# Attention feeding two feed-forward layers: feed-forward in parts of 256 tokens, begun after two blocks of attention

**Trace summary.** One profiled execution on the slowest core, in us unless ns is written; L12 is line 12 of the kernel. 1 busy time (PEld: TensorE's weight loads), 2 busy tenths in 40 slices (PEclk: granted clock), 3 DMA queues, 4 the chain that ended last, 5 costly groups with the idle time before them and its releaser, 6 DMA issues.

```text
span 932.7 us, 20476 instructions
## 1 busy us (share of the span) xinstructions
PE 900.8 (97%) x8784; PEld 875.6 (94%) x8784; DVE 532.5 (57%) x650; ACT 299.8 (32%) x515; POOL 233.0 (25%) x165
## 2 busy tenths in 40 slices
PE   4699999999999999999999899999999999999997
PEld 3599999999999999999999899999999999999997
DVE  7697968776786888587578543333333333332322
ACT  2343233223323222322344342332332332332322
POOL 4587633333343433333233210000000000000000
PEclk8799999999999999999999999999999999999999
DMA  6633211311211121210123200100200100100000
GB/s 227 197 125 109 97 47 47 106 55 47 81 57 47 47 81 47 80 69 1 69 69 121 100 2 2 68 1 1 68 2 1 69 1 1 70 1 1 35 1 35
DMA packets 21113, 53.27 MB, mean 57 GB/s; under 512 B 2336, under 2 KB 2336, under 8 KB 21024
## 3 DMA queue, kind: packets, MB, share of 16 engines
q1 hardware_dynamic: 21024, 51.98, 17.1%
HBM read 42.53 MB, written 9.44 MB: 56 GB/s over the span
## 4 chain that ended last, share of the span: by engine, by line
PE 93%; DVE 3%; issue 1%; ACT 0%; ACTq 0%; DVEq 0%
PE acc L552 44%; PE hid L536 41%; PE att L598 4%; PE att L575 3%; DVE g_lo L464 1%; PE att L585 1%; PE att L563 1%; DVE qk_in L401 0%; DVE x_lo L438 0%; DVE act_t L446 0%; DVE g_t L395 0%; ACT o_sb L339 0%; DVE score L409 0%; ACT act_v L300 0%; DVE state L424 0%
## 5 line engine op out<-in xcount | busy, mean ns | idle before, releaser
L552 PE MATMUL acc<-g_hi,wo_hi 128*128 128x256 f32 x1152 | 234.2, 285 | 5.9 <-DVE g_lo L464 5.9
L536 PE MATMUL hid<-x_hi,wi_hi 128*128 128x256 f32 x1152 | 226.1, 278 | 3.6 <-DVE x_lo L430 3.6
L552 PE MATMUL acc<-g_lo,wo_hi 128*128 128x256 f32 x1152 | 225.6, 277 | 0.0
L536 PE MATMUL hid<-x_hi,wi_lo 128*128 128x256 f32 x1152 | 225.3, 277 | 0.0
L552 PE MATMUL acc<-g_hi,wo_lo 128*128 128x256 f32 x1152 | 225.2, 277 | 0.0
L536 PE MATMUL hid<-x_lo,wi_hi 128*128 128x256 f32 x1152 | 225.0, 277 | 0.0
L457 DVE TENSOR_TENSOR g_f<-hid,act_v 128x512 f32<-128x512 f32 x96 | 66.4, 692 | 263.1 <-ACT act_v L303 263.1
L552 PEld LDWEIGHTS acc<-g_hi,wo_hi 128*128 128x128 f32 x1152 | 174.0, 189 | 16.0 <-DVE g_lo L464 8.8
L536 PEld LDWEIGHTS hid<-x_hi,wi_hi 128*128 128x128 f32 x1152 | 174.1, 188 | 4.5 <-issue 3.8
L552 PEld LDWEIGHTS acc<-g_hi,wo_lo 128*128 128x128 f32 x1152 | 174.5, 189 | 0.0
L552 PEld LDWEIGHTS acc<-g_lo,wo_hi 128*128 128x128 f32 x1152 | 174.4, 188 | 0.0
(11 more groups left out here) (45 smaller groups left out, 514.9 us busy)
## 6 DMA issues: line engine op xcount, KB each, us to landing
raw<-w_dram SPq DMA_DIRECT2D x32, 384.0 KB, 3.2
a_in<-alpha_dram SPq DMA_DIRECT2D x24, 258.5 KB, 3.8
qk_in<-k_dram SPq DMA_DIRECT2D x24, 256.0 KB, 2.8
qk_in<-q_dram SPq DMA_DIRECT2D x24, 256.0 KB, 2.7
v_in<-v_dram SPq DMA_DIRECT2D x24, 256.0 KB, 3.3
x_scratch<-o_sb SPq DMA_DIRECT2D x6, 768.0 KB, 4.8
qk_in<-x_scratch SPq DMA_DIRECT2D x6, 768.0 KB, 5.5
out_dram<-o_sb SPq DMA_DIRECT2D x6, 768.0 KB, 4.0
```

Source lines behind the costliest of these rows:

```text
L536: last = nc.tensor.matmul(hid[:, s % 2, part], wt[:, f, s * P:(s + 1) * P], x[:, T % 2, f, part], start=(f == 0 and n == 0 and part is HAL ...
L552: last = nc.tensor.matmul(acc[:, o, part], wt[:, s, o * P:(o + 1) * P], g[:, s % GB, part], start=(s == 0 and n == 0 and part is HALVES[0] ...
```

**Starting point.**

| what | value |
|---|---|
| measured time, median | 935.36 us |
| profiled execution, its own time / its span | 934.75 us / 932.7 us |
| PE busy | 900.8 us, 97% of the span, 8784 matmuls |
| DVE, ACT, POOL busy | 532.5, 299.8, 233.0 us |
| granted TensorE clock, whole span | 0.989 |
| granted clock in 0 to 20, 20 to 30, 30 to 50 us | 0.91, 0.66, 0.83 |
| DVE, gate: maximum (L446), product (L450) | 688 and 1369 ns each, 96 of each |
| DVE, scans (L382, L395), k times h (L401), one mask (L409) | 1221, 1990, 1427, 667 ns |
| PE, 18 matmuls of an up or a down product away from the attention | 2.04 us |
| POOL, g_lo (L265) and wi_lo (L146) | 1306 and 2009 ns each |

**Computes.**

```python
def _attn_ref(q, k, v, alpha):            # each (4, 8, 768, 48)
    for t in range(S):
        state = alpha[:, :, t, :, None] * state + np.einsum('bhd,bhe->bhde', k[:, :, t], v[:, :, t])
        y[:, :, t] = np.einsum('bhd,bhde->bhe', q[:, :, t], state)
    return y

def _moe_ref(x, w_in, w_out):             # 3072 tokens, 384 -> 2048 -> 384
    h = x @ w_in
    g = np.where(h >= 1, h, np.where(h <= -1, 0.0, (h + 1) ** 2 / 4))
    return g @ w_out

def _moe2_ref(x, w_in, w_out):
    h = x @ w_in
    g = np.maximum(0.01 * h, h)
    return g @ w_out

def reference(**kwargs):
    x = attn_out.transpose(0, 2, 1, 3).reshape(B * S, H * D)   # attn_out = _attn_ref(q, k, v, alpha)
    x = _moe_ref(x=x, **moe_kwargs)
    return _moe2_ref(x=x, **moe2_kwargs)
```

**Patch.** The tile of 512 tokens becomes a part of 256 tokens (two blocks), and a step takes 256 hidden features in place of 128, so that a step still has 18 matmuls up and 18 down, each of 256 columns, and there are 96 steps in each layer as before. Only blocks 0 and 1 are computed ahead of the first step; blocks 2 to 23 are woven into steps 0 to 87, behind the up product of a step. Block 1 uses the three banks of `acc` in place of those of `att`. ScalarE writes the first two states. The down product runs two steps behind up through the whole kernel, with no drain at the end of a part. The weights' low parts in the first part are made by GpSimd (down weights and the first two up pieces) and VectorE (the other up pieces), with six raw buffers in place of three. Outputs have two buffers and one copy for a part; the last part is copied and stored by bank. The maximum of the gate is written into `hid` itself. Long runs of removed lines, which stand in the kernel above, are left out below.

```diff
-TILES = CHUNKS
...
-PIECES = 8
-FP = NF // PIECES
-PW = KD * FP * P
-RAWS = 3
+PARTS = BLOCKS // 2
+PT = 2 * P
+STEPS = NF // 2
+LAYER = PARTS * STEPS
+PW = KD * 2 * P
+RAWS = 6
 LAG = 2
 GB = 4
-AHEAD = 6
-HALVES = (slice(0, TOK // 2), slice(TOK // 2, TOK))
+WI, WO = 0, 1
+ORDER = [(WI, 0), (WI, 1), (WI, 2), (WO, 0), (WI, 3), (WO, 1), (WI, 4), (WO, 2),
+         (WI, 5), (WO, 3), (WI, 6), (WO, 4), (WI, 7), (WO, 5), (WO, 6), (WO, 7)]
+PIECES = len(ORDER)
...
-        x_hi = sb("x_hi", [P, 2, KD, TOK], F32R)
-        x_lo = sb("x_lo", [P, 2, KD, TOK], F32R)
+        x_hi = sb("x_hi", [P, 2, KD, PT], F32R)
+        x_lo = sb("x_lo", [P, 2, KD, PT], F32R)
         act_v = sb("act_v", [P, 2, TOK])
-        act_t = sb("act_t", [P, TOK])
...
-        o_sb = sb("o_sb", [P, KD, TOK])
-        x2_in = qk_in[:, 0:KD * TOK].rearrange("p (k t) -> p k t", k=KD)
+        o_sb = sb("o_sb", [P, 2, KD, PT])
+        x2_in = qk_in[:, :].rearrange("p (r c) -> p r c", r=2)[:, :, 0:KD * PT]
...
+        def bank(n, j):
+            return acc[:, j, :] if n == 1 else att[:, j, :]
+
+        def before(n):
+            return n - 1 if n > 2 else 0
+
+        def x_count(part):
+            return 2 * (part + 1) if part < PARTS else BLOCKS + part - PARTS + 1
...
             load_alpha(0)
             load_k(0)
             load_q(0)
-            load_v(0)
             load_alpha(1)
-            load_weight(0)
             load_k(1)
             load_q(1)
+            load_v(0)
+            load_weight(0)
             load_v(1)
             load_weight(1)
+            load_alpha(2)
             load_weight(2)
...
+            load_k(2)
+            load_alpha(3)
+            load_weight(3)
+            load_q(2)
+            load_v(2)
+            load_weight(4)
+            load_weight(5)
+            load_k(3)
+            load_alpha(4)
+            load_q(3)
+            load_v(3)
+            for G in range(LAYER):
+                for m in (RAWS + 2 * G, RAWS + 2 * G + 1):
+                    if m < PIECES:
+                        load_weight(m)
+                n = (G + 15) // 4
+                if G % 4 == 1 and n < BLOCKS:
+                    load_k(n)
+                if G % 4 == 2 and n + 1 < BLOCKS:
+                    load_alpha(n + 1)
+                if G % 4 == 3 and n < BLOCKS:
+                    load_q(n)
+                    load_v(n)
+                if G % STEPS == 2 and G > STEPS:
+                    store_x2(G // STEPS - 1)
+                if LAYER - 2 * STEPS <= G < LAYER - 2 * STEPS + RAWS:
+                    load_weight(PIECES + G - LAYER + 2 * STEPS)
+                if G == LAYER - STEPS:
+                    load_x2(0)
                     load_x2(1)
-            store_x2(TILES - 1)
-            for u in range(TILES):
-                if 2 <= u + 1 < TILES:
-                    load_x2(u + 1)
+                for m in {2: (6,), 3: (7,), 4: (8,), 5: (9, 10), 6: (11, 12), 7: (13, 14)}.get(G - LAYER + STEPS, ()):
+                    load_weight(PIECES + m)
...
+            u = PARTS - 1
+            sp.wait_ge(act_copied, 1)
+            sp.dma_start(out[u][:, 0:PT], o_sb[:, u % 2, 0, :]).then_inc(out_stored[u % 2], 16)
+            sp.wait_ge(dve_copied, 1)
+            sp.dma_start(out[u][:, PT:2 * PT], o_sb[:, u % 2, 1, :]).then_inc(out_stored[u % 2], 16)
+            sp.wait_ge(act_copied, 2)
+            sp.dma_start(out[u][:, 2 * PT:3 * PT], o_sb[:, u % 2, 2, :]).then_inc(out_stored[u % 2], 16)
+            sp.wait_ge(out_stored[0], 16 * (PARTS // 2))
+            sp.wait_ge(out_stored[1], 16 * (PARTS // 2 + 2))
...
             gain_step(0)
...
+            gain_step(1)
+            split_lo(piece(0, WI, 0))
+            split_lo(piece(0, WI, 1))
+            gain_step(2)
+            for G in range(LAYER):
+                n = G // 4 + 2
+                if n + 1 < BLOCKS:
+                    if G % 4 == 1 and n + 1 >= B:
+                        decay_step(n + 1)
+                    if G % 4 == 2:
+                        gain_step(n + 1)
+                if G < STEPS:
+                    split_lo(piece(0, WO, G))
+                if G >= LAYER - STEPS + 3:
+                    split_lo(piece(1, WO, G - LAYER + STEPS - 3))
+                lo_step(G)
+            for j in range(STEPS - 3, STEPS):
+                split_lo(piece(1, WO, j))
...
+            def first_state_step(n):
+                act.wait_ge(kv_done, n + 1)
+                new = state[:, n]
+                kv = bank(n, 2)[:, 0:PAIRS * HEADW].rearrange("d (g e) -> d g e", g=PAIRS)
+                nc.scalar.activation(new[0:HALF, :, 0:32], kv[0:HALF, :, 0:32], ACT.Copy).then_inc(state_added, 1)
+                nc.scalar.activation(new[HALF:P, :, 32:64], kv[HALF:P, :, 0:32], ACT.Copy).then_inc(state_added, 1)
+                nc.scalar.activation(new[:, :, 64:96], kv[:, :, 32:64], ACT.Copy).then_inc(state_added, 1)
...
+            def out_step(part):
+                act.wait_ge(down_done, STEPS * (part + 1))
+                if 2 <= part < PARTS + 2:
+                    act.wait_ge(x2_stored[part % 2], 16 * (part // 2))
+                elif part >= PARTS + 2:
+                    act.wait_ge(out_stored[part % 2], 16 * ((part - PARTS) // 2))
+                nc.scalar.activation(o_sb[:, part % 2, :, :], acc[:, :, 0:PT],
+                                     ACT.Copy).then_inc(out_copied, 1)
...
             act.wait_ge(dve_consts, 4)
+            nc.scalar.activation(warm[:], half_bias[:], ACT.Copy)
+            act.wait_ge(pool_consts, 5)
             k_step(0)
...
+            split_hi(act, 0)
+            k_step(1)
+            split_hi(act, 1)
+            first_state_step(0)
+            x_step(0)
+            first_state_step(1)
+            x_step(1)
+            split_hi(act, 2)
+
+            for G in range(2 * LAYER):
+                part, j = divmod(G, STEPS)
+                n = G // 4 + 2
+                if j == 2 and part:
+                    out_step(part - 1)
+                v_step(G)
+                if G:
+                    hi_step(G - 1)
+                if G % 4 == 3 and n < BLOCKS:
+                    x_step(n)
+                if G % 4 == 0 and n < LAST:
+                    k_step(n)
+                if G < 6:
+                    split_hi(act, 3 + 2 * G)
+                    split_hi(act, 4 + 2 * G)
+                if G == 6:
+                    split_hi(act, PIECES - 1)
+                if 0 <= G - (LAYER - STEPS + 3) < STEPS:
+                    split_hi(act, piece(1, WO, G - (LAYER - STEPS + 3)))
+                if 0 <= G - (LAYER - STEPS) < STEPS:
+                    split_hi(act, piece(1, WI, G - (LAYER - STEPS)))
+                if j == 3 and PARTS <= part + 1 < 2 * PARTS:
+                    x2_step(part + 1)
+            hi_step(2 * LAYER - 1)
+            last = (2 * PARTS - 1) % 2
+            act.wait_ge(out_stored[last], 16 * (PARTS // 2 - 1))
+            act.wait_ge(last_down, 1)
+            nc.scalar.activation(o_sb[:, last, 0, :], acc[:, 0, 0:PT],
+                                 ACT.Copy).then_inc(act_copied, 1)
+            act.wait_ge(last_down, 3)
+            nc.scalar.activation(o_sb[:, last, 2, :], acc[:, 2, 0:PT], ACT.Copy).then_inc(act_copied, 1)
...
+            def gate_step(G):
+                dve.wait_ge(v_ready, G + 1)
+                nc.vector.tensor_tensor(hid[:, G % 2, :], hid[:, G % 2, :], act_v[:, G % 2, :],
+                                        ALU.max).then_inc(t_ready, 1)
+                dve.wait_ge(t_ready, G + 1)
+                if G >= 2:
+                    dve.wait_ge(g_lo_ready, G - 1)
+                nc.vector.scalar_tensor_tensor(g_f[:, G % 2, :], act_v[:, G % 2, :], 1.0, hid[:, G % 2, :],
+                                               ALU.min, ALU.mult).then_inc(g_ready, 1)
...
             scan_g(0)
             kh_step(0)
+            scan_h(1)
+            scan_g(1)
+            kh_step(1)
             dve.wait_ge(pool_consts, 5)
...
+            mask_step(0)
+            mask_step(1)
+            x_step(0)
+            scan_h(2)
+            x_step(1)
+            scan_g(2)
+            kh_step(2)
+
+            for G in range(LAYER):
+                n = G // 4 + 2
+                if G % 4 == 0:
+                    gate_step(G)
+                    if n + 1 < BLOCKS:
                         scan_h(n + 1)
-                    if s % 4 == 1:
-                        if n + 1 < BLOCKS:
-                            scan_g(n + 1)
+                if G % 4 == 1:
+                    gate_step(G)
+                    if n + 1 < BLOCKS:
+                        scan_g(n + 1)
+                    if n < BLOCKS:
                         mask_step(n)
-                    if s % 4 == 2:
-                        if n + 1 < BLOCKS:
-                            kh_step(n + 1)
-                        if n < LAST:
-                            add_step(n)
-                    if s % 4 == 3:
+                if G % 4 == 2:
```

(193 more changed lines are left out.)

310 lines of the change are left out of this document (80 added, 230 removed).

**Outcome.** The edit saved 2.9% of the run time.

The changed kernel takes 908.57 us (median of 4 runs, 906.4 to 908.78) against 935.18 us; the ratio is 0.9706, with a 95% interval of 0.9681 to 0.973. The profiled execution took 908.36 us, its span is 906.6 us. The prediction was 918 us, with a range of 911 to 927: the direction was right, and the time lies 2.4 us under the range.

The account below looks back on a forecast made before the run. The prediction took the two attention chains to hold the opening and TensorE to be full behind it; 935.4 - 21 + 8 - 5.9 - 2.5 + 4.5 = 918.5 us, forecast as 918 us, range 911 to 927.

Parts of the forecast that it names:

- The start of the first up product: Opening: the first up product waits for two blocks instead of four, at about 20 us, 21 us earlier.
- Two more blocks of attention woven into the steps: Woven steps: blocks 2 and 3 are now woven in too, which costs about 8 us.
- The first eight steps: First eight steps: new weight pieces every step, a busy VectorE and a still low clock, charged at 4.5 us.
- The drains: End of each tile: the drain goes, and with it the waits of 5.9 us for g_lo.
- The end: End of the kernel: copies split by bank and a small last store, counted as 2.5 us less.
- The low part of x: Borders of parts: x_lo must end within one down product after the mix, fits by 0.46 us; costs nothing or tenths.

**Why the direction was right and the time was too high.**

**The main cause.** The forecast was 918 us, with a range of 911 to 927, and 908.57 us were measured. The measured gain is 26.6 us, 26.1 in the spans. Its largest part, 13.2 us, comes from the stretch behind the last attention block: the last steps of layer 1 and the whole of layer 2. There the kernel before lost 13.5 us against 2.04 us a product (one up or down product, 18 matmuls), and the kernel after loses 0.3. Two changes make that part together. The first is that the down products, which run two steps behind the up products, are no longer drained after every 16 steps (a drain is where the last down products of a tile follow its last up product at once): with drains put back alone, the new kernel took 919.76 us, 11.2 us more. The second is that at the end of layer 1 GpSimd makes g_lo (the low part of the gate's result, which a down product waits for) and VectorE makes the low parts of the up weights: with the old division put back alone, the new kernel took 911.4 us, 2.8 us more by two runs, with 1.5 us of waits for g_lo in its trace where the new kernel has none. In the old kernel, g_lo moved to GpSimd alone brought 3.7 us (6 us in that tile, of which 2.1 us went again in layer 2, at a slower rate of TensorE). The drains taken out alone brought 6.7 us, and both together 13.5 us in the one run that can be compared. Next come the two blocks fewer ahead of the first step (914.12 us with four blocks ahead, so 5.5 us), a shorter opening for the same blocks (4.3 us by the traces), and the end (2.7 us by the traces).

**The start of the first up product, put at about 20 us: right.** It came at 19.60 us, from 40.96. But the 21 us are not all due to starting after two blocks. With four blocks ahead and all else as in the new kernel it came at 32.42, so 12.8 us are due to the two blocks and 8.5 us to the new order of the opening. Which part of that new order brings them was not tested. In the kernel before, VectorE had waited 1.03 and 1.32 us for a load of alpha, and its scan for g took 2.86 us instead of 1.22 in blocks 2 and 3; with four blocks ahead in the new kernel these scans took 1.22.

**Two more blocks of attention woven into the steps, put at 8 us: right.** From the fifth up product to the end of the woven steps the kernel before took 397.14 us with 154 products and the kernel after 434.30 us with 168, and 434.30 - 397.14 - 14 x 2.04 = 8.6 us.

**The first eight steps, charged at 4.5 us for weights, a busy VectorE and a low clock: too much.** The first four steps took 21.39 us where they had taken 18.88, so 2.5 us, and the next four took 20.19 us, no more than four steps with a block do later (20.96). The new opening kept the granted clock at 1.00 up to 20 us and 0.97 from 20 to 30; before it was 0.66 from 20 to 30. The one real stall is of the kind that was charged for, 3.4 us at the third up product, for the low part of a weight piece that VectorE made behind a scan of 2.83 us. The up product behind it took 3.77 us in place of 2.04, and the granted clock was 0.86 from 30 to 40 us.

**The drains, put at 5.9 us: the step that failed.** The prediction took the waits for g_lo, seven of them with 5.9 us in all, as the whole price of the drains at the ends of the tiles, without looking where they lay. The stretch behind the attention gained 13.2 us. All seven waits lie between 456 and 530 us, in one tile of twelve. By windows of the kernel before (length, then the busy time of TensorE with its number of matmuls; the granted clock is the third number from the end):

```profile
456.00:470.00 14.00, 13.21 (x116) 13.01 (x115) 7.98 (x10) 6.62 (x11) 1.84 (x1) 1.00 0.24 85
470.00:480.00 10.00, 9.58 (x84) 9.38 (x83) 7.48 (x8) 3.89 (x6) 3.36 (x2) 1.00 0.15 42
...
520.00:530.00 10.00, 7.58 (x52) 7.38 (x52) 5.24 (x5) 2.57 (x4) 2.28 (x2) 0.83 0.26 79
```

0.8 us are idle at the tile's start and 2.4 at its drain; the other 2.7 us, five waits, lie between, where there is no drain. Those five are collisions of VectorE with GpSimd. In four of them g_lo itself took 2.35 us, and in one, of 1.03 us, other work of VectorE ahead of it was slow. The timeline of the kernel before shows one of each kind:

```profile
474.40 1.84 POOL L146 TENSOR_TENSOR wi_lo<-raw,wi_hi 128x768 fp32r<-128x768 f32 x1 [7.40 <-ACT wi_hi L141]
...
473.83 0.69 DVE L450 SCALAR_TENSOR_TENSOR g_f<-act_v,act_t 128x512 f32<-128x512 f32 x1
474.44 2.35 DVE L464 TENSOR_TENSOR g_lo<-g_f,g_hi 128x512 fp32r<-128x512 f32 x1
...
487.35 1.85 POOL L146 TENSOR_TENSOR wo_lo<-raw,wo_hi 128x768 fp32r<-128x768 f32 x1 [0.45 <-ACT wo_hi L141]
...
487.37 0.68 DVE L446 TENSOR_TENSOR act_t<-hid,act_v 128x512 f32<-128x512 f32 x1
488.08 1.66 DVE L450 SCALAR_TENSOR_TENSOR g_f<-act_v,act_t 128x512 f32<-128x512 f32 x1
```

GpSimd's split began at 474.40 and ended at 476.24; VectorE's g_lo, due at 474.44, ended at 476.79, 0.55 us behind that. The Trainium skill, in "SBUF — State Buffer", section "SBUF: two separate sides", says that VectorE and GpSimd share one pair of ports under an exclusive lock, which a VectorE instruction with two inputs in SBUF contends for against a GpSimd instruction that reads SBUF, and that the loser blocks until the other's instruction ends. The trace agrees: 2.35 us instead of 0.69. The gate's maximum, which reads `hid` in PSUM (the memory that TensorE writes to), took 0.68 us beside the split at 487.35, and the gate's product behind it, with two inputs in SBUF, took 1.66 us in place of 0.69. The kernel after writes the maximum into `hid`, so that the product has one input in PSUM, and its mean fell from 1369 to 687 ns over 96 instructions. What that is worth in time was not tested alone; in the kernel before, the slow product stands ahead of the one wait of 1.03 us.

A wait also cost more than its idle time. The 18 matmuls behind each of the first six took 2.31 to 2.33 us in place of 2.04, and after 2.4 us of idleness the granted clock was 0.83 over 520 to 530 us (a mean over its two levels, 1.2 and 2.4 GHz), so that 36 matmuls took 5.97 us in place of 4.08. In this way 5.9 us of waits became 9.5 us lost, and layer 2, where no wait of TensorE is listed at all, still lost 4.0 us around its six drains (6.52 and 6.36 us in place of 6.12). Idle time found by the view of waits was taken for the whole cost, and the part that was no drain was counted as one, though the new division of work removed it: the term was 5.9 and is 13.2, and these 7.3 us are most of the miss of 9.4. Most of the rest is the charge for the first steps, 2.0 us too high.

**The end, put at 2.5 us less: right.** From the last down product to the end of the span 5.28 us became 2.61.

**The low part of x, ready only 0.46 us ahead of each new part of 256 tokens, and charged with nothing: right.** No wait of TensorE is listed behind 29 us.

**What to carry to other kernels.**

Ask of a total of waits where in the span they lie, and then count what each stage takes against its undisturbed rate; here the stage lost 9.5 us where the waits said 5.9, and another lost 4.0 where they said nothing. If a pipeline of products runs a fixed number of steps behind, let it run through the borders of tiles: here, in a drain, the last down product follows its up product by two products in place of four, so that all engines in the chain between them have half the time. While GpSimd works on SBUF, give VectorE's instructions with two inputs in SBUF to places with slack, not to the chain that TensorE waits for.

**What was not expected of the hardware.**

TensorE showed two rates of issue at a granted clock of 1.00: 2.04 us for 18 matmuls of 256 columns (113 ns each) and 2.12 us (118 ns each). A small gap can put it into the slower one. In the old kernel without drains and with g_lo by GpSimd, one product took 2.21 us at 492.27, with no wait listed, and all later ones took 2.12; that is 937.9 us instead of 921.9 for the kernel. In the new kernel with g_lo on VectorE, 194 products in a row, to the end, ran at 2.12 (927.44 us against 911.4). The kernel before, in its profiled run at 934.75 us, left the slower rate again each time: behind a small gap in the drain at 591.18 it ran five products at 2.12, and from 606.28 on at 2.04. In the old kernel with g_lo by GpSimd the slower rate held from 527.36 to the next drain, at 589.01. In the new kernel drained again it held from 524 to 590 us, over a drain at 577.18. So, in these runs, a drain was often both a way into the slower rate and the way out of it, and a kernel without drains kept it to the end once it had entered it, in all three traces that show this. None of the changed kernel's four runs (906.4 to 908.78 us) kept it to the end. What in TensorE makes the two rates was not tested. The Trainium skill, in "TensorE: Matmul & The Clock Gate", section "Wait — 56ns, not 53.3ns?", gives columns / 2.4 GHz + about 2.5 ns from start to start, which for 256 columns would be an estimate of 109 ns; the measured 113 and 118 ns, each with a weight load of its own, are both above it, and the measurement decides.
